# Expert weights read with a step of 16 and 12 bytes between the columns of a stationary tile

### What does this kernel compute?

```python
def _attn_ref(r, k, v, w, u):                      # 4 batches, 8 heads, 768 tokens, head size 48
    for t in range(S):
        cur = np.einsum('bhd,bhe->bhde', u[None] * kt, vt)
        y[:, :, t] = np.einsum('bhd,bhde->bhe', rt, state + cur)
        state = w[None, :, :, None] * state + np.einsum('bhd,bhe->bhde', kt, vt)

def _moe_ref(x, domain_probs, w1, w2):             # 3072 tokens, 384 dimensions, 4 experts of 1024 features
    p = domain_probs / (domain_probs.sum(-1, keepdims=True) + 1e-09)
    for e in range(E):
        h = np.maximum(x @ w1[e], 0.0)
        out += p[:, e:e + 1] * (h @ w2[e])

def _moe2_ref(x, w_in, w_out):                     # 2048 features
    h = x @ w_in
    g = h * np.cos(h)
    return g @ w_out
```

### What was edited?

A stationary tile no longer takes 128 adjacent columns of `w_split`. The up tile `ft` takes every fourth column (FT = 4) of a stretch of 512, a step of 16 bytes, and the down tile `m` takes every third (KT = 3) of a stretch of 384, a step of 12 bytes. So feature 4p + ft stands in partition p of tile ft, and dimension 3p + m in partition p of tile m. The host lays the rows of the down weights, the rows of the second layer's up weights and the output out to agree.

```diff
@@ -162,12 +162,10 @@
         UP_HI, UP_LO, DN_HI, DN_LO = range(4)
 
         def up(parity, part, k, ft):
-            c = k * FU + ft * 128
-            return w_split[:, parity, part, c:c + 128]
+            return w_split[:, parity, part, k * FU + ft:(k + 1) * FU:FT]
 
         def down(parity, part, ft, m):
-            c = ft * DM + m * 128
-            return w_split[:, parity, part, c:c + 128]
+            return w_split[:, parity, part, ft * DM + m:(ft + 1) * DM:KT]
 
         ps = ctx.enter_context(nc.psum_tensor("ps", [128, 8, 512], F32))
 
@@ -1246,9 +1244,9 @@
     dp = moe_domain_probs.reshape(B, NC, C, E).transpose(1, 0, 2, 3).reshape(128, N // 128, E).transpose(0, 2, 1)
     halves = UNITS1 // E
     up1 = moe_w1.reshape(E, KT, 128, halves, FU).transpose(0, 3, 2, 1, 4).reshape(UNITS1, 128, WCOLS)
-    up2 = moe2_w_in.reshape(KT, 128, UNITS2, FU).transpose(2, 1, 0, 3).reshape(UNITS2, 128, WCOLS)
-    dn1 = moe_w2.reshape(UNITS1, FT, 128, DM).transpose(0, 2, 1, 3).reshape(UNITS1, 128, WCOLS)
-    dn2 = moe2_w_out.reshape(UNITS2, FT, 128, DM).transpose(0, 2, 1, 3).reshape(UNITS2, 128, WCOLS)
+    up2 = moe2_w_in.reshape(128, KT, UNITS2, FU).transpose(2, 0, 1, 3).reshape(UNITS2, 128, WCOLS)
+    dn1 = moe_w2.reshape(UNITS1, 128, FT, DM).reshape(UNITS1, 128, WCOLS)
+    dn2 = moe2_w_out.reshape(UNITS2, 128, FT, DM).reshape(UNITS2, 128, WCOLS)
     arrays = {
         "rk_groups": rk_groups, "v_groups": v_groups, "wu": wu, "dp": dp, "w_up": np.concatenate([up1, up2]),
         "w_dn": np.concatenate([dn1, dn2]), "masks": level_masks(),
@@ -1263,4 +1261,4 @@
     build(nc, out=out, p_rows=p_rows, **aps)
     result = run_bass_kernel_spmd(nc, [arrays], core_ids=[0]).results[0]["out"]
 
-    return result.reshape(NC, 128, KT, B, C).transpose(3, 0, 4, 2, 1).reshape(N, DM)
+    return result.reshape(NC, 128, KT, B, C).transpose(3, 0, 4, 1, 2).reshape(N, DM)
```

### What did one profiled run look like?

How to read it: one execution, slowest core, us unless ns; L and a number is a source line. 1 busy time by engine, 2 the same in 40 slices (tenths; PEclk the granted TensorE clock), 3 DMA queues, 4 the chain that set the end, 5 groups by cost and what they waited for, 6 DMA issues and landing times.

```text
span 1364.8 us, 25701 instructions
## 1 busy us (share of the span) xinstructions
PE 1348.2 (99%) x9552; PEld 1131.8 (83%) x9552; DVE 745.7 (55%) x1079; ACT 606.2 (44%) x1137; POOL 404.5 (30%) x303
## 2 busy tenths in 40 slices
PE   7999999999999999999999999999999999999998
PEld 6999978888888888888888888888888888888886
DVE  8788755434443333333344433344676777776766
ACT  6799953211111111111111111122677777777775
POOL 8899861101101001001011011011354344344332
PEclk9899999999999999999999999999999999999999
DMA  8687621101101101101101101111000000000011
GB/s 290 220 262 261 220 89 39 39 16 39 39 16 42 43 15 38 38 15 38 38 15 38 38 18 44 38 38 38 0 23 23 0 24 23 0 23 0 24 47 70
DMA packets 36425, 79.40 MB, mean 58 GB/s; under 512 B 4000, under 2 KB 4128, under 8 KB 36384
## 3 DMA queue, kind: packets, MB, share of 16 engines
q1 hardware_dynamic: 36240, 78.88, 17.5%
q10 hardware_dynamic: 144, 0.00, 0.0%
HBM read 69.38 MB, written 4.77 MB: 54 GB/s over the span
## 4 chain that ended last, share of the span: by engine, by line
PE 94%; POOL 2%; issue 2%; DVE 2%; DMA 0%; SPq 0%; ACT 0%; DVEq 0%; POOLq 0%
PE ps L1101 43%; PE ps L1114 42%; PE ps L1002 2%; PE ps L1041 2%; POOL r_sc L405 2%; PE ps L1078 1%; PE ps L1070 1%; PE ps L1030 1%; DMA rk<-rk_groups 0%; PE ps L1091 0%; DVE k_mix L769 0%; DVE h_ang L914 0%; POOL x_lo L410 0%; DVE acc L971 0%; POOL k_st L420 0%
## 5 line engine op out<-in xcount | busy, mean ns | idle before, releaser
L1114 PE MATMUL ps<-h_hi,w_split 128*128 128x512 f32 x1728 | 578.7, 389 | 1.5 <-DVE h_lo L924 1.5
L1101 PE MATMUL ps<-x_hi,w_split 128*128 (+1 forms) x1728 | 578.5, 389 | 1.0 <-issue 1.0
L600 ACT ACTIVATE h_hi<-ps 128x512 fp32r<-128x512 f32 x192 | 114.9, 598 | 621.8 <-PE ps L1101 621.8
L840 DVE SCALAR_TENSOR_TENSOR h_lo<-ps,h_hi 128x512 fp32r<-128x512 f32 x192 | 132.8, 691 | 463.2 <-ACT h_hi L600 463.2
L1114 PEld LDWEIGHTS ps<-h_hi,w_split 128*128 128x128 f32 x1728 | 324.4, 188 | 69.9 <-DVE h_lo L924 2.4
L1101 PEld LDWEIGHTS ps<-x_hi,w_split 128*128 128x128 f32 x1728 | 324.3, 188 | 68.8 <-issue 1.4
L1114 PE MATMUL ps<-h_lo,w_split 128*128 128x512 f32 x864 | 336.1, 389 | 0.0
L1101 PE MATMUL ps<-x_lo,w_split 128*128 (+1 forms) x864 | 336.1, 389 | 0.0
L431 POOL TENSOR_TENSOR w_split<-w_raw,w_split 128x512 f32 (+1 forms) x72 | 105.0, 1461 | 683.1 <-ACT w_split L572 683.1
L468 POOL TENSOR_TENSOR h_lo<-h_ang,h_hi 128x512 fp32r<-128x512 f32 x94 | 121.9, 1297 | 248.0 <-ACT h_hi L653 248.0
L1101 PEld LDWEIGHTS ps<-x_lo,w_split 128*128 128x128 f32 x864 | 162.2, 188 | 33.6
(11 more groups left out here) (80 smaller groups left out, 986.0 us busy)
## 6 DMA issues: line engine op xcount, KB each, us to landing
rk<-rk_groups SPq DMA_DIRECT2D x23, 1280.0 KB, 6.1
p_bc<-p_rows SPq DMA_DIRECT2D x48, 256.0 KB, 3.2
w_raw<-w_up SPq DMA_DIRECT2D x12, 768.0 KB, 4.9
w_raw<-w_dn SPq DMA_DIRECT2D x12, 768.0 KB, 5.4
vv<-v_groups SPq DMA_DIRECT2D x24, 256.0 KB, 3.1
out<-acc SPq DMA_DIRECT2D x5, 768.0 KB, 3.9
x_lo<-y_sb SPq DMA_DIRECT2D x36, 96.0 KB, 2.5
rk<-rk_groups SPq DMA_DIRECT2D x1, 768.0 KB, 4.7
```

Of the source, the lines that this page charges most:

```text
L600: nc.scalar.activation(h_hi[k % HB][:, :], ps[:, k % 2, :], ACT.Relu).then_inc(relu_hi, 1)
L840: nc.vector.scalar_tensor_tensor(h_lo[k % HB][:, :], ps[:, k % 2, :], 0.0, h_hi[k % HB][:, :].bitcast(F32), ALU.max, ALU.subtract).then_in ...
L1101: last = nc.tensor.matmul(ps[:, k % 2, :], up(parity, w, i, k % FT), x[:, i, ds(col, TB)], start=i == 0 and n == 0, stop=i == KT - 1 and n ...
L1114: last = nc.tensor.matmul(ps_acc[half][:, m, :], down(parity, w, ft, m), h[k % HB][:, :], start=ft == 0 and n == 0, stop=ft == FT - 1 and ...
```

### What were the times without the change?

| what | before |
|---|---|
| time, median of 3 runs | 1372.01 us |
| profiled execution | 1366.6 us |
| its span | 1364.8 us |
| granted TensorE clock, mean | 0.997 |
| TensorE matmuls busy (PE) | 1348.2 us, 99% |
| TensorE weight loads busy (PEld) | 1131.8 us, 83% |
| VectorE, ScalarE, GpSimd busy | 745.7, 606.2, 404.5 us |
| chain that ended last | PE 94%, of it L1101 (up) 43% and L1114 (down) 42% |

### What was predicted before the run?

The prediction took TensorE's moving stream as the bound, with weight loads hidden. In the likeliest case its terms summed to 0, leaving the time at 1371 us, range 1363 to 1560 us.

### Faster or slower?

The edit cost 3.0% of the run time.

The changed kernel takes 1412.02 us (median of 4 runs, 1406.7 to 1413.82) against 1373.07 us before (median of 4, 1366.37 to 1374.21): 1.0305 times as long, 95% interval 1.0274 to 1.0336.

What follows compares the result with a forecast made beforehand.

Steps and rivals of the forecast that it cites:

- What bounds the kernel: Expert products on TensorE, never idle from about 180 us: the moving stream sets the end, one matmul every 226 ns, loads hidden.
- That the change adds no instruction, transfer or wait: Whole kernel: the change removes and adds no instruction, byte of transfer or wait; it only lets each load fetch columns with gaps.
- That the load has slack for gaps because it reads at half the moving side's pace: Expert weight loads: about 0.8 ns per column against 0.44 ns on the moving side, slack expected to swallow most gap cost.
- That a load can grow by 38 ns before it shows: Expert weight loads: could grow from 188 to 226 ns, 0.3 ns per column, hidden under the matmul before.
- The warning from the attention's matmuls: A 16-byte-step moving operand cost 1.3 ns per column extra; on up loads, 134 ns per matmul, about 1720 us.
- The smaller penalty: Loads of both expert products: 0.4 to 0.6 ns per column, costing 13 to 39 ns on 5184 matmuls, 67 to 200 us.

### Why was the prediction wrong?

**The main cause.** The kernel went from 1373.07 to 1412.02 us because all 5184 matmuls of the expert products went from 226.7 to 235 ns apart (44 us between the profiled executions, 1366.6 and 1412.8 us), for two reasons that happen to give the same distance. Reading columns with gaps (a stepped load) slows the weight load itself: with matmuls cut to 128 columns the loads follow each other at 112 ns without gaps, 175 ns with a step of 12 bytes and 234 ns with a step of 16 bytes. The up load's 234 ns is more than a matmul's 227 ns, so an up matmul can follow no sooner: its mean distance is 234 to 235 ns whether the matmul moves 128, 384 or 512 columns. The down load's 175 ns still hides, but stepped loads throw the 512-column matmuls out of their regular 227 ns: with every load stepped they stand at 235.5 ns, and where only one down load of nine is stepped the six matmuls behind the one that it runs beside still lose time (29 of 33 ns), although for five of them neither their own load nor the load beside them has gaps.

**What bounds the kernel: right.** The prediction took the stream of moving columns for what sets the end, with the loads hidden. So it was before: with 384 moving columns instead of 512 the distance without gaps fell from 226.7 to 173.3 ns. After the change the chain is still TensorE's (92% of the span), and no other engine has more than 2% of it, though the up matmuls' distance of 234.9 ns is then no longer the stream's alone.

**That the change adds no instruction, transfer or wait: right as to instructions and transfers.** Their numbers are unchanged (25701 instructions, 79.40 MB).

**That the load has slack for gaps because it reads at half the moving side's pace: the step that failed.** From that pace the prediction expected a gap to cost next to nothing, so that the loss would be 0. There is no such slack on the load: a gap costs it (234 - 112) / 128 = 0.95 ns per column at 16 bytes and (175 - 112) / 128 = 0.5 ns at 12 bytes. And hiding what it costs was not enough, as the down products show: 235.5 ns with a load that needs 175 ns. The Trainium skill, page "SBUF — State Buffer", section "Specifications (TRN2)", says that SBUF has lines of 16 bytes and that at least two hits on a line are needed for full bandwidth. By that rule, the trace agrees on loads with steps of 2, 3 and 4 columns (196, 252 and 310 ns against 188 ns without gaps), but not on a step of 12 columns, which should cost as much as a step of 4 and took 368 ns.

**That a load can grow by 38 ns before it shows: wrong in both directions.** The 38 ns were the matmul's 227 ns less the load's 188 ns in the trace. But that duration is not the pace of loads, as the 310 ns of the up load at a distance of 235 ns show: its end reaches into the next load. And a load that stays inside the 38 ns can cost: in a run with a step of 8 bytes in both products it took 196 ns, and the distance was 235.4 ns all the same.

**The warning from the attention's matmuls (1.3 ns per column for a step of 16 bytes): the right direction, mis-sized.** On the load it is 0.95 ns, and of the 122 ns by which the up load grew only 8 ns reached the distance, since 234 - 112 = 122 ns of pace had 227 - 112 = 115 ns to hide in. The prediction turned the whole growth beyond 38 ns into loss (134 ns on each up matmul, 1720 us). It also had no term for what a load costs that stays hidden, as in the down products: half of the loss. Nor could its row show what the read alone costs: in the kernel that attention matmul also writes its output with a step of 16 bytes.

**The smaller penalty (0.4 to 0.6 ns per column on both products, 67 to 200 us): right in direction, for another reason.** The 12-byte step's 0.5 ns lies in that span, but its loss does not come from the growth beyond 38 ns. By that rule the measured growth of the records, 122 ns (up) and 64 ns (down), would have cost (84 + 26) ns on 2592 matmuls each, 285 us, and put the time near 1660 us. That 1412 us lies inside the predicted range of 1363 to 1560 us is therefore luck: a growth that was underrated and a room that was underrated cancelled.

**What stays open.** Why a hidden load disturbs the matmuls was not settled. It is no fixed price (with 384 columns a step of 8 bytes left the distance at 174 against 173 ns), and not only a matter of the load beside or of the matmul's own load. The matmuls behind a single stepped load have the distances that also follow a wait in the kernel before, where no load has gaps (figures in the last section), which speaks for a rhythm that is lost and found again. What throws the stream out of it, a collision of the two reads or the hand-over of the weights, was not separated. Nor can it be told whether the up products, relieved of their load's 234 ns, would stand at the same 235 ns for the second reason.

### What carries over to other kernels?

Read a stationary operand with adjacent columns, and let the host or an earlier copy pay for the order. The duration of a load in the trace is neither its pace nor its slack: shorten the matmul until it no longer hides the load, and read the distance from start to start. Where TensorE runs at a perfectly regular distance, look at that distance, not at busy shares, since a change that leaves every load hidden can still cost 4% of it (235.4 against 226.7 ns with a step of 8 bytes).

### What did the runs show of the hardware?

The regular distance is a state that can be lost and found again. In the kernel before, all but 38 of the 5183 distances are 226 or 227 ns, and the others stand at the start and near the end, most of them at waits and right behind them, though no expert load has gaps. Timelines of the kernel before, matmuls and then a load, after a wait near the end:

```profile
1359.22 0.40 PE L1114 MATMUL ps<-h_lo,w_split 128*128 128x512 f32 x1
1359.46 0.63 PE L1114 MATMUL ps<-h_hi,w_split 128*128 128x512 f32 x2
1359.93 0.40 PE L1114 MATMUL ps<-h_lo,w_split 128*128 128x512 f32 x1
1360.17 0.62 PE L1114 MATMUL ps<-h_hi,w_split 128*128 128x512 f32 x2
1360.62 0.40 PE L1114 MATMUL ps<-h_lo,w_split 128*128 128x512 f32 x1
...
1359.70 0.19 PEld L1114 LDWEIGHTS ps<-h_lo,w_split 128*128 128x128 f32 x1
```

From 1359.22 to 1360.62 six matmuls are 1400 / 6 = 233 ns apart, with loads of 0.19 us as ever. The products end there; after a wait at the start of the expert layers the stream finds back:

```profile
188.15 0.39 PE L1101 MATMUL ps<-x_lo,w_split 128*128 128x512 f32 x1
188.38 0.62 PE L1101 MATMUL ps<-x_hi,w_split 128*128 128x512 f32 x2
188.84 0.40 PE L1101 MATMUL ps<-x_lo,w_split 128*128 128x512 f32 x1
...
189.53 0.39 PE L1101 MATMUL ps<-x_lo,w_split 128*128 128x512 f32 x1
...
190.44 0.39 PE L1101 MATMUL ps<-x_hi,w_split 128*128 128x512 f32 x1
```

To the nanosecond the distances from 188.15 on are 231, 236, 228, 233, 230 and then 227 ns. Behind a single stepped load they end in the same sequence: 231, 231, 231, 236, 228, 233, 231 and then 227 ns. The regular distances of 512 and 384 columns, 226.7 and 173.3 ns, both lie 13.3 ns above one column per cycle at 2.4 GHz (213.3 and 160 ns), the granted clock of 1.00. And a step of 12 columns (48 bytes) is dearer than one of 4: 268 ns against 235 ns a matmul.
